# Attention keys and queries loaded by DMA in transposed row order, block means copied within SBUF, four value slots

**Profiler page.** The page is one execution under the profiler, slowest core; times in us unless marked ns, Lnnn a source line. Parts: engine busy times, 40 slices in busy tenths (PEclk is TensorE's granted clock), DMA queues, the critical chain, the costliest instruction groups (busy, mean ns, idle before and its releaser), DMA issues.

```text
span 541.1 us, 9598 instructions
## 1 busy us (share of the span) xinstructions
PE 515.8 (95%) x3866; PEld 442.7 (82%) x3866; DVE 270.2 (50%) x442; ACT 234.6 (43%) x413; POOL 89.9 (17%) x123
## 2 busy tenths in 40 slices
PE   7598978799999999999999999999999999999997
PEld 6487867688998989899888888888888888888885
DVE  6577877667766867547762323243222334222222
ACT  5586856655675664535652222133222233222221
POOL 6671221212553021351010000000000000000000
PEclk9798999899999999999999999999999999999999
DMA  8955677895869848687410000040000012000002
GB/s 244 272 165 129 189 191 233 237 358 170 296 207 348 294 168 306 191 315 250 161 57 0 1 0 1 15 141 0 2 1 0 1 39 79 0 1 0 1 0 78
DMA packets 62657, 69.53 MB, mean 129 GB/s; under 512 B 22512, under 2 KB 47088, under 8 KB 62232
## 3 DMA queue, kind: packets, MB, share of 16 engines
q1 hardware_dynamic: 59160, 57.36, 33.5%
q0 software_dynamic: 3456, 11.60, 6.2%
HBM read 58.88 MB, written 10.06 MB: 127 GB/s over the span
## 4 chain that ended last, share of the span: by engine, by line
PE 84%; DVE 5%; DMA 5%; SPq 2%; ACT 1%; issue 1%; POOL 1%; ACTq 0%; DVEq 0%; POOLq 0%
PE psum L932 26%; PE psum L934 25%; PE psum L933 25%; DMA k_raw<-in_k 1%; PE psum L926 1%; DMA x_rows_sb<-x_rows,gather_tab 1%; PE psum L718 1%; DMA v_blk<-in_v 1%; PE psum L1036 1%; POOL v_blk L581 1%; DVE neg_max L1397 1%; DMA mean_rows<-v_mean 1%; PE psum L845 1%; PE psum L780 1%; SPq L378 1%
## 5 line engine op out<-in xcount | busy, mean ns | idle before, releaser
L1781 DVE TENSOR_TENSOR h_sq<-h_relu 128x512 f32<-128x512 f32 x48 | 33.2, 692 | 140.2 <-ACT h_relu L1331 140.2
L1331 ACT ACTIVATE h_relu<-psum 128x512 f32<-128x512 f32 x48 | 28.7, 598 | 145.8 <-PE psum L934 145.8
L932 PE MATMUL psum<-wb_hi,h_hi 128*128 128x512 f32 x208 | 82.5, 396 | 0.1
L934 PE MATMUL psum<-wb_hi,h_lo 128*128 128x512 f32 x208 | 81.1, 390 | 0.0
L933 PE MATMUL psum<-wb_lo,h_hi 128*128 128x512 f32 x208 | 81.0, 389 | 0.0
L932 PE MATMUL psum<-x_hi,win_hi 128*128 128x512 f32 x192 | 74.9, 390 | 0.0
L933 PE MATMUL psum<-x_lo,win_hi 128*128 128x512 f32 x192 | 74.7, 389 | 0.0
L934 PE MATMUL psum<-x_hi,win_lo 128*128 128x512 f32 x192 | 74.7, 389 | 0.0
L932 PE MATMUL psum<-x_hi,wa_hi 128*128 128x256 f32 x224 | 63.8, 285 | 0.0
L934 PE MATMUL psum<-x_hi,wa_lo 128*128 128x256 f32 x224 | 63.4, 283 | 0.0
L933 PE MATMUL psum<-x_lo,wa_hi 128*128 128x256 f32 x224 | 63.4, 283 | 0.0
(11 more groups left out here) (211 smaller groups left out, 873.4 us busy)
## 6 DMA issues: line engine op xcount, KB each, us to landing
w_raw<-in_moe_w SPq DMA_DIRECT2D x56, 512.0 KB, 5.6
win_raw<-in_moe_w_in POOLq DMA_DIRECT2D x8, 512.0 KB, 6.5
w_raw<-in_moe_w_out SPq DMA_DIRECT2D x8, 512.0 KB, 4.4
k_raw<-in_k SPq DMA_DIRECT2D x8, 384.0 KB, 3.6
q_raw<-in_q SPq DMA_DIRECT2D x8, 384.0 KB, 4.9
v_blk<-in_v SPq DMA_DIRECT2D x3, 1024.0 KB, 6.1
v_win<-in_v SPq DMA_DIRECT2D x16, 192.0 KB, 3.5
x_rows<-x_all SPq DMA_DIRECT2D x8, 384.0 KB, 4.8
```

Source lines behind the costliest of these rows:

```text
L932: pe.matmul(o, l_hi, r_hi, start=start, stop=False)
L934: return pe.matmul(o, l_lo, r_hi, start=False, stop=stop)
L1331: act.activation(h_relu[f % 2][:, :], ps_h2[:, f % 2, :], ACT.Relu).then_inc(relu_made, 1)
L1781: dve.tensor_tensor(h_sq[f % 2][:, :], h_relu[f % 2][:, :], h_relu[f % 2][:, :], ALU.mult)\
```

**Starting point.**

- time, median of 3 runs: 544.11 us (lowest 543.42)
- span of the profiled execution: 541.1 us
- PE busy (matmul): 515.8 us, 95% of the span
- DVE busy: 270.2 us, 50%
- ACT busy: 234.6 us, 43%
- POOL (GpSimd) busy: 89.9 us, 17%
- DMA moved: 69.53 MB in 62,657 packets, 22,512 of them under 512 B
- chain that ended last: PE 84%, DVE 5%, DMA 5%, SPq 2%

**Reference program.**

```python
# attention: q, k, v are (2, 8, 768, 64) float32
k_sum = k.reshape(B, H, nb, 32, D).max(axis=3)       # 24 block keys of a head
v_sum = v.reshape(B, H, nb, 32, D).mean(axis=3)      # 24 block values of a head
scores_l = where(|i - j| < 16, scale * q @ k.T, -1e9)
scores_s = scale * q @ k_sum.T + log(32)
a = softmax(concat([scores_l, scores_s]))
x = a @ concat([v, v_sum])                           # then rows of 8 * 64 = 512
...
x = moe(x)       # top-1 of 8 experts, 512 -> 1024 -> 512, float32
return relu(x @ w_in) ** 2 @ w_out                   # 512 -> 2048 -> 512
```

**Modification.**

- `q_heads` and `k_heads` are viewed as `p j (b h) d`: the DMA writes the two heads side by side, [128, 6, 2, 64], in contiguous pieces of 256 bytes at both ends instead of 1,536. The regrouping copies on VectorE and ScalarE and their tiles go; TensorE transposes from the loaded tiles, of which there are three for keys and three for queries.
- The block sums go from `v_mean` to `v_win` by DMA, without DRAM; a head's 24 rows can lie in two chunks, so that a pair takes two or three transfers.
- `v_win` has four slots used in turn; a load waits for the pair four before.
- SyncE's order changes: pair 1's keys and queries before the values, pair 2's before the first means, the second and third `v_blk` later, and in the loop keys and queries first.
- VectorE sums its blocks ahead of the first row maximum.

```diff
 def v_slot(it, par):
-    return par + 2 * (isinstance(it, int) and it == PAIRS // 2 - 1)
+    return (2 * it + par) % SLOTS                    # SLOTS = 4
+def mean_pieces(pair):
+    pieces = []
+    for hh in range(2):
+        at, end = NSUM * (2 * pair + hh), NSUM * (2 * pair + hh + 1)
+        done = 0
+        while at < end:
+            count = min(end, (at // P + 1) * P) - at
+            pieces.append((at // P, at % P, hh, done, count))
+            at, done = at + count, done + count
+    return pieces
...
-        q_heads = q.rearrange("b h (p j) d -> p (b h) (j d)", p=P)
+        q_heads = q.rearrange("b h (p j) d -> p j (b h) d", p=P)
...
             def load_qk(pair):
-                    if not (isinstance(pair, int) and pair == 0):
-                        sp.wait_ge(copied, pair)
-                    sp.dma_start(dst[:, :, :, :].rearrange("p h j d -> p h (j d)"),
-                                 src[:, bass.ds(2 * pair, 2), :]).then_inc(loaded, 16)
+                slot = pair % RAWS                   # RAWS = 3
+                    if pair >= RAWS:
+                        sp.wait_ge(qk_filled, 3 * (pair - RAWS) + fills)
+                    sp.dma_start(dst[:, :, :, :], src[:, :, 2 * pair:2 * pair + 2, :]).then_inc(loaded, 16)
...
-            def load_near(it, par, free=False):
-                if not free:
-                    sp.wait_ge(pv_done, 2 * (2 * it + par) - 2)
+            def load_near(it, par):
+                pair = 2 * it + par
+                if pair >= SLOTS:
+                    sp.wait_ge(pv_done, 2 * (pair - SLOTS) + 2)
...
             def load_means(it, par):
-                if it > 0:
-                    sp.dma_start(v_win[slot][SUM0:COLS, 0, :, 0:D], mean_heads[:, 4 * it + 2 * par:4 * it + 2 * par + 2, :])\
...
+                for chunk, at, hh, done, count in mean_pieces(2 * it + par):
+                    sp.wait_ge(mean_made[chunk], 1)
+                    mean = v_mean[at:at + count, chunk, :]
+                    rows = slice(SUM0 + done, SUM0 + done + count)
+                    if it == 0:
+                        sp.dma_start(v_win[slot][rows, :, hh, 0:D], mean.unsqueeze(1).broadcast_to([count, SUBS, D]))\
+                          .then_inc(v_loaded[slot], 16)
+                    else:
+                        sp.dma_start(v_win[slot][rows, 0, hh, 0:D], mean).then_inc(means_loaded[slot], 16)
...
             load_qk(0)
             sp.dma_start(v_blk[:, 0, :], v_blocks[:, 0, :]).then_inc(vb_loaded[0], 16)
+            load_qk(1)
...
-            load_near(0, 0, free=True)
-            load_qk(1)
+            load_near(0, 0)
             sp.wait_ge(zeros_made, 2)
-            load_near(0, 1, free=True)
-            sp.wait_ge(mean_made, 1)
-            sp.dma_start(mean_dram[0:P, :], v_mean[:, 0, :]).then_inc(means_stored[0], 16)
-            sp.dma_start(v_blk[:, 1, :], v_blocks[:, 1, :]).then_inc(vb_loaded[1], 16)
-            sp.wait_ge(means_stored[0], 16)
+            load_near(0, 1)
+            load_qk(2)
             load_means(0, 0)
             load_means(0, 1)
-            load_qk(2)
-            sp.dma_start(v_blk[:, 2, :], v_blocks[:, 2, :]).then_inc(vb_loaded[2], 16)
+            sp.dma_start(v_blk[:, 1, :], v_blocks[:, 1, :]).then_inc(vb_loaded[1], 16)
             load_qk(3)
             sp.wait_ge(late_zeros_made, 1)
-            sp.wait_ge(means_stored[1], 16)
-            for it in range(1, PAIRS // 2 - 1):
+            load_near(1, 0)
+            sp.dma_start(v_blk[:, 2, :], v_blocks[:, 2, :]).then_inc(vb_loaded[2], 16)
+            load_near(1, 1)
+            load_means(1, 0)
+            load_means(1, 1)
+            for it in range(2, PAIRS // 2):
                 for par in range(2):
+                    load_qk(2 * it + par)
                     load_near(it, par)
-                    if it == 1 and par == 1:
-                        sp.wait_ge(means_stored[2], 16)
                     load_means(it, par)
-                    load_qk(2 * it + 2 + par)
-            for par in range(2):
-                load_near(PAIRS // 2 - 1, par, free=True)
-                load_means(PAIRS // 2 - 1, par)
...
-                pool.dma_start(mean_dram[c * P:(c + 1) * P, :], v_mean[:, c, :]).then_inc(means_stored[c], 16)
...
-                    side = (k_side if what == "k" else q_side)[par]
+                    raw = (k_raw if what == "k" else q_raw)[pair % RAWS]
...
-                act.copy(q_side[par][:, :, :, :].rearrange("p j h d -> p h j d"), q_raw[:, :, :, :])\
-                   .then_inc(q_regrouped, 1)
...
-                dve.tensor_copy(k_side[par][:, :, :, :].rearrange("p j h d -> p h j d"), k_raw[:, :, :, :])\
-                   .then_inc(k_regrouped, 1)
...
-            row_max(0, 0, 0)
             sum_blocks()
+            row_max(0, 0, 0)
             row_max(0, 0, 1)
-            regroup_k(0, 1, first=True)
             move_kq(0, 1, first=True)
```

More of the change, by code:

```diff
@@ L61 @@
 WARM = 14
+SLOTS = 4
+RAWS = 3
 def v_slot(it, par):
-    return par + 2 * (isinstance(it, int) and it == PAIRS // 2 - 1)
+    return (2 * it + par) % SLOTS
[9 more added lines that the diff above has]
+    return pieces
 def build(nc, q, k, v, emb, tau, w1, w2, w_in, w_out, out):
@@ L80, in build @@
         y_dram = nc.dram_tensor("y_rows", [N + HB * P, DM], F32).ap()
-        mean_dram = nc.dram_tensor("mean_rows", [B * H * NSUM, D], F32).ap()
         ident = sb("ident", [P, P])
@@ L165, in build @@
         hots.close()
[L166 to L169, removed]
+        q_raw = [sb(f"q_raw{i}", [P, TILES, 2, D], scope=one) for i in range(RAWS)]
+        k_raw = [sb(f"k_raw{i}", [P, TILES, 2, D], scope=one) for i in range(RAWS)]
         x_t1 = sb("x_t1", [P, KC, S], scope=one)
@@ L249, in build @@
         before_made = sem("before_made")
[L250 to L253, removed]
+        k_loaded = [sem(f"k_loaded{i}") for i in range(RAWS)]
+        q_loaded = [sem(f"q_loaded{i}") for i in range(RAWS)]
         v_loaded = [sem(f"v_loaded{i}") for i in range(4)]
         vb_loaded = [sem(f"vb_loaded{i}") for i in range(3)]
-        mean_made = sem("mean_made")
+        mean_made = [sem(f"mean_made{i}") for i in range(3)]
         means_loaded = [sem(f"means_loaded{i}") for i in range(4)]
         means_spread = sem("means_spread")
-        means_stored = [sem(f"means_stored{i}") for i in range(3)]
         emb_loaded = sem("emb_loaded")
@@ L339, in build @@
         out_stored = sem("out_stored")
-        q_heads = q.rearrange("b h (p j) d -> p (b h) (j d)", p=P)
-        k_heads = k.rearrange("b h (p j) d -> p (b h) (j d)", p=P)
+        q_heads = q.rearrange("b h (p j) d -> p j (b h) d", p=P)
+        k_heads = k.rearrange("b h (p j) d -> p j (b h) d", p=P)
         v_heads = v.rearrange("b h (i r) d -> r (b h) i d", r=QS)
         v_blocks = v.rearrange("b h (n t) d -> (b h n) (t d)", t=BLOCK).rearrange("(c p) x -> p c x", p=P)
-        mean_heads = mean_dram.rearrange("(h n) d -> n h d", n=NSUM)
         w1_view = w1.rearrange("e (k p) (c f) -> e c p k f", p=P, c=PIECES)
@@ L361, in load_qk @@
             def load_qk(pair):
-                for dst, src, loaded, copied in ((k_raw, k_heads, k_loaded, k_regrouped),
-                                                 (q_raw, q_heads, q_loaded, q_regrouped)):
-                    if not (isinstance(pair, int) and pair == 0):
-                        sp.wait_ge(copied, pair)
-                    sp.dma_start(dst[:, :, :, :].rearrange("p h j d -> p h (j d)"),
-                                 src[:, bass.ds(2 * pair, 2), :]).then_inc(loaded, 16)
-            def load_near(it, par, free=False):
-                if not free:
-                    sp.wait_ge(pv_done, 2 * (2 * it + par) - 2)
+                slot = pair % RAWS
+                for dst, src, loaded, fills in ((k_raw[slot], k_heads, k_loaded[slot], 2),
+                                                (q_raw[slot], q_heads, q_loaded[slot], 3)):
+                    if pair >= RAWS:
[5 more added lines that the diff above has]
+                    sp.wait_ge(pv_done, 2 * (pair - SLOTS) + 2)
                 slot = v_slot(it, par)
@@ L375, in load_near @@
                 for hh in range(2):
-                    src = v_heads[:, bass.ds(4 * it + 2 * par + hh, 1), :, :]
+                    src = v_heads[:, bass.ds(2 * pair + hh, 1), :, :]
                     sp.dma_start(dst[PAD:PAD + QS, :, hh, 0:D], src[:, 0, :, :]).then_inc(v_loaded[slot], 16)
@@ L583, in _ @@
                     width //= 2
-                after(pool.tensor_tensor(v_mean[:, c, :], v_blk[:, c, 0:D], v_blk[:, c, D:2 * D], ALU.add))
-                pool.dma_start(mean_dram[c * P:(c + 1) * P, :], v_mean[:, c, :]).then_inc(means_stored[c], 16)
+                pool.tensor_tensor(v_mean[:, c, :], v_blk[:, c, 0:D], v_blk[:, c, D:2 * D], ALU.add)\
+                    .then_inc(mean_made[c], 1)
+                if c == 1:
+                    pool.wait_ge(mean_made[1], 1)
+                    end_waits()
```

(35 more changed lines are left out.)

**Estimate beforehand.** It took SyncE's queue order and the turn-taking of PE, DVE and ACT to bound the attention's first 60 us. 2.6 + 3.2 + 2.5 - 0.5 = 7.8 us, with 0.9 about 8.7, gave 535.4 us, between 530.0 and 541.0.

**After the run.** The kernel now needs 1.5% more time.

| | time, median | ratio to the kernel before, 95% interval | span of the profiled execution |
|---|---|---|---|
| before | 544.38 us | | 541.1 us |
| after | 552.11 us | 1.015 (1.0129 to 1.0172) | 550.9 us |

The change made the kernel about 8 us slower; 535.4 us, with 530.0 to 541.0, had been forecast. One of the four runs of the kernel before was a slow one of 734.87 us: it counts in the median of 544.38 and is left out of the ratio.

What follows compares the result with a forecast made beforehand.

Steps and rivals of the forecast that it cites:

- That fits into an 8 us step beside the values: Smaller packets of keys and queries: about 3.4 us of all engines per pair fit into later steps; 0.5 us lost at the start.
- The price of a piece: DMA cost of one small packet of keys or queries: 17.5 ns, so about 3.4 us for a pair's 3,072 pieces.
- The rival told in the prediction: Small packets crowd the first 30 us, delaying value blocks, GpSimd and keys; end near 549 us; no chance of its own given.
- With the means taken straight from SBUF those keys leave some 8 us earlier, and about 3.2 us go: Pair 2's step: SyncE no longer sits behind the means' 4.51 us store, so pair 4's keys leave earlier; gain about 3.2 us.
- About 2.6 us: Attention's start: without the key copy on DVE, PE no longer waits 2.62 us for pair 1's regrouped keys; gain about 2.6 us.
- Over five steps I put it at 2.5 us: Further attention steps: each loses the 0.56 us key copy from a nearly full DVE; gain 2.5 us over five steps.
- The 0.9 us for the x stores: Gain of 0.9 us from x stores that leave earlier, added to the attention's 7.8 us and carried to the end.

**Why the prediction was wrong.**

**The main cause.** The kernel became slower because its keys and queries are read in pieces of 256 bytes instead of 1,536, in the attention's first part, where the loads set the pace. With wide pieces put back and all else as changed the kernel took 544.96 us against 552.11; with small pieces alone in the old kernel it took 550.41 against 543.94. The difference is 6.5 to 7.2 us in four settings: the old order of loads, the changed one, one with the third value block, pair 4's keys and pair 2's means moved up, and that last one with the loads of pairs 3 to 7 issued by ScalarE instead of SyncE. There it stays at 7.0 us, so what costs is not who issues these loads; the rates point to the transfers on the DMA engines (whether in the reads, the writes or the descriptors was not tried). At full share the engines moved about 225 GB/s in small pieces and about 400 in larger ones, 3.5 against 2.0 us for a pair's keys and queries. An estimate from these rates, for the five pairs whose keys PE needs by about 50 us, is 5 x 1.5 = 7.5 us, near what was measured. It is rough: the engines were not full all that time. In three of the settings PE was 6.6 to 7.9 us later with small pieces than with wide ones when pair 2's first probabilities turned (before 51 us); in the changed order it was 1.8 us later there, 5.5 at pair 3's and 8.5 at pair 5's.

The other half of the miss is that the gains did not come: 9.2 us had been summed up (2.6 + 3.2 + 2.5 + 0.9), and with wide pieces all the rest of the change comes to a ratio of 1.0011 (0.9988 to 1.0034).

The Trainium skill, "DMA: Bandwidth & Descriptors", section Specifications, puts the least transfer for full rate at 512 bytes; the rates of this case agree in direction. Its section "Why small descriptors are slow (HBM only)" works out 27% of fixed cost for a 256-byte descriptor, besides descriptor traffic; here the rate was 44% lower (225 against 400 GB/s).

**The failed step: "That fits into an 8 us step beside the values; at the start, where the queue is full, I allow 0.5 us."** The term for the smaller packets was mis-sized: 0.5 us, and it measured about 7. The price of a piece was right: 17.5 ns, forecast as 3.4 us a pair, was 3.5 us by the rate above. But it was set against the idle DMA share of the later steps, while the loads of pairs 0 to 4 all leave in the first 40 to 50 us. From 10 to 30 us the DMA engines of the kernel before were already full (us, busy time of PE, PEld, DVE, ACT and POOL, granted clock, DMA share, GB/s):

```profile
10.00:20.00 10.00, 5.52 (x112) 4.82 (x112) 4.62 (x11) 3.39 (x8) 6.25 (x13) 0.87 1.01 255
20.00:30.00 10.00, 8.08 (x155) 7.16 (x156) 6.81 (x13) 6.36 (x17) 7.95 (x7) 0.79 0.98 294
```

There was no room there for 1.5 us more of every pair. The rival told in the prediction, small pieces that crowd the start and delay the value blocks, GpSimd and the later keys, is in the main what happened, and it named 549 us: GpSimd began to sum the second and third value block at 30.23 and 43.16 us instead of 21.20 and 28.12, and PE waited 10.0 us for pair 4's keys. Of the later steps, which the rival had all wait for keys, only pair 4's did, for 1.85 us.

**"With the means taken straight from SBUF those keys leave some 8 us earlier, and about 3.2 us go": wrong in sign.** Pair 4's keys left at 47.42 us instead of 37.10, and even with wide pieces at 40.91. SyncE no longer waits for a store, but pair 3's values stand ahead of these keys now, and issuing the means became dearer: 2 or 3 transfers a pair of about 0.76 us each, where one of 0.38 us did. Added up over SyncE's rows ahead of pair 5's keys, issuing took 26.8 us before and 52.9 us after, of which the means 2.8 and 9.7; pair 4's values stand ahead of these keys now too, and issues held up by a full queue are in the sum. The prediction counted the wait that went and not the issues that came.

**What the prediction did not see: the third value block.** It was issued at 20.73 us before and at 36.78 after; with wide pieces in the new order it was 30.91, so 10 of the 16 us are the order's. GpSimd must sum it before it spreads pair 2's means, so the spread ended at 51.8 us, in a tie with the late keys. Either alone could not be mended: with only the keys moved up the time rose to 555.46 us, PE waiting 13.25 us for pair 2's values; with only the block moved up it was 551.50, PE waiting 7.44 us for the keys. With both moved up, and pair 2's means with them, pair 2's step was short, but pair 1's took 13.5 us, PE waited 5.30 us for pair 5's keys, and the time was 552.08 us. The wait moved at each reordering while the time stayed at 551.50 us or more, which fits a limit that all these loads share, and not one wrong place in the queue.

**"About 2.6 us" at the start: 1.0 us.** Without the key copy pair 1's first transposes ran at 14.44 instead of 16.66 us, but the next ones then waited 2.50 us for ScalarE's move of those keys, which comes behind the first row maximum and its exponentials; pair 0's probabilities turned at 20.68 instead of 21.68 us. By pair 1's first probabilities, at 31.04 against 31.09, that 1.0 us was gone.

**"Over five steps I put it at 2.5 us" for the removed copies: little of it.** The step of pair 3 took 8.14 us with the copies and 8.12 us without them (with wide pieces in the new order): PE itself was busy for 9.73 of the 10 us from 50 us on, so VectorE's load does not set that step. The steps of pairs 4 and 5 did get shorter, 12.54 and 10.91 us instead of 13.13 and 11.90. But pair 5's took 11.00 us also where only the pieces were made small and the copies stayed, so its gain is not theirs; the 0.6 us of pair 4's step can be, which was not tested apart.

**The 0.9 us for the x stores.** No run shows it. With wide pieces the first of these stores left at 69.59 instead of 74.96 us, but the rows for the experts were fetched from 95.22 instead of 93.45 us, released by VectorE's table for them.

**Why the rest comes to nothing with wide pieces.** It is a balance. PE was 1.6 us ahead when pair 2's first probabilities turned (37.82 against 39.39 us); pair 2's step then took 16.2 us instead of 11.4, with pair 4's keys at 40.91 and the third value block at 30.91 us; the steps of pairs 4 and 5 won 1.6 us back. PE was then 1.6 us late (85.57 against 84.00 us at pair 6's first probabilities) in these two executions; the medians lie 1.0 us apart. Whether an order exists that gains the forecast 8 us with wide pieces stays open; with the value block, pair 4's keys and pair 2's means moved up and the keys and queries of pairs 3 to 7 issued by ScalarE the ratio was 0.9986 (0.9969 to 1.0003).

**What to carry to other kernels.**

Price an added transfer by the DMA share of the stretch in which it must land, not by that of the steady loop: where the share is already 1.0, take its full time as delay until a run shows otherwise. Folding a regrouping copy into the access pattern of a load trades engine time for shorter pieces; first see whether the copy is on the path at all, by the step that holds it. If a wait jumps to another tile at each reordering while the time stays, stop reordering and count the bytes and pieces ahead of it.

**What was not expected of the hardware.**

- An issue can block for long: SyncE's transfer of `tau`, 0.43 us to issue in the kernel before, took 4.28 us behind the small pieces of the first two pairs' keys and queries and the first value block, and one of the values took 5.19 us. In the same order with wide pieces the transfer of `tau` took 0.49 us, and one of the values 4.22. In a timeline this looks like work of SyncE and is no wait for a semaphore. That a full queue is what blocked it is read from the traces, not tested apart.
- Taking the keys and queries of pairs 3 to 7 off SyncE won little: with small pieces 552.08 against 550.41 us, 1.7 us; against the kernel before on the same chip (543.23 and 544.21 us) they are 8.9 and 6.2 us slower, 2.7 us apart. The Trainium skill, "DMA: Bandwidth & Descriptors", section "Issuing engines are not separate DMA queues", says that issuing from several engines saves only the sequencer's time; this run agrees.
- The long wait also cost TensorE its clock: behind the 10.0 us of idling the product with the values took 1.57 us where it takes 0.92, at a granted clock of 0.50 (52.6 to 54.2 us), the lower of its two levels, 1.2 GHz; over 40 to 60 us the granted clock was 0.74 against 0.91 before.
